# Another order for the front of an attention, Fourier-mixing and MLP kernel: loads, key jobs, sums and the first norm in other slots

### What does this kernel compute?

```python
B, H, S, D = 4, 8, 576, 64
scores = q @ k.transpose(0, 1, 3, 2) / sqrt(D)             # fp32, H = 8 heads
mask = (rel >= 0) & (rel < 64)                             # rel = query row - key row
attn = softmax(where(mask, scores, -1e9))                  # rows of 576
x = (attn @ v).transpose(0, 2, 1, 3).reshape(B, S, 512)

u = x + real(fft(fft(x, axis=1), axis=2))                  # mixing over rows and channels
un = (u - mean(u)) / sqrt(var(u) + 1e-6)
x = u + relu(un @ w_ch1) @ w_ch2                           # 512 -> 2048 -> 512

h = relu(x.T @ w_tok1) @ w_tok2                            # 576 -> 256 -> 576 over rows
u = x + h.T
out = u + relu(u @ w2_ch1) @ w2_ch2                        # 512 -> 1536 -> 512
```

### What does the change do?

Nothing that is computed changes. Moved are:

- On the load queue: queries and keys of the first four tiles are issued ahead of the first values; the mask goes behind the second tile's; the table of the row transform goes ahead of the last of these loads, the channel table to the end. Each of these gets its own semaphore, so PE starts on the identity alone. First MLP weights are loaded 3 to 4 tiles later and split one batch later.
- On POOL: the channel table is split in the sixth tile's slot, not ahead of all tiles.
- On PE: key transposes go directly behind the probability transposes, ahead of transforms; the first norm's transposes go one slot earlier.
- Key copies out of PSUM: for tiles 0 to 8 on DVE in place of ACT; for later tiles on ACT, ahead of the next tile's exponentials, not behind.
- The first MLP block's norm: statistics, square root and scaling one tile earlier, so that one tile's exponentials come after the square root.

```diff
             load_qk(0)
-            sp.dma_start(ident[:, :], ident_d).then_inc(const_in, 16)
-            sp.dma_start(mask[:, :, :], mask_d).then_inc(const_in, 16)
+            sp.dma_start(ident[:, :], ident_d).then_inc(ident_in, 16)
             load_qk(1)
+            sp.dma_start(mask[:, :, :], mask_d).then_inc(mask_in, 16)
+            load_qk(2)
+            load_qk(3)
             sp.wait_ge(cleared, 1)
             load_v(0)
-            load_qk(2)
-            for t in range(1, NT):
-                load_v(t)
-                if t + 2 < NT:
-                    load_qk(t + 2)
+            load_qk(4)
+            load_v(1)
             load_qk(5)
+            load_v(2)
+            sp.dma_start(seq_raw[:, :, :, :], dft_seq_d).then_inc(seq_in, 16)
+            load_qk(6)
+            load_v(3)
+            load_qk(7)
+            load_v(4)
             sp.dma_start(mirror[:, :, :], mirror_d).then_inc(mirror_set, 16)
-            sp.dma_start(seq_raw[:, :, :, :], dft_seq_d).then_inc(tables_in, 16)
-            load_qk(6)
-            sp.dma_start(ch_raw[:, :, :], dft_ch_d).then_inc(tables_in, 16)
-            load_qk(7)
+            sp.dma_start(ch_raw[:, :, :], dft_ch_d).then_inc(ch_in, 16)
...
-                if n == 6:
+                if n == 9:
                     load_w1(sp, w1a, NF1 // 4, 0)
-                if n == 9:
+                if n == 13:
                     load_w2_part(sp, 0)
...
-            pool.wait_ge(tables_in, 32)
+            pool.wait_ge(seq_in, 16)
             for j in range(KT):
                 split(seq_raw[:, j, :, :], seqh[:, j, :, :], seql[:, j, :, :], tables_ready)
-            for c in range(FT):
-                split(ch_raw[:, c, :], chh[:, c, :], chl[:, c, :], tables_ready)
-            pool.wait_ge(mirror_set, 16)
...
-                if t in (2, 3) and b == 1:
+                if t in (2, 3) and b == 2:
                     for j in range(2 * (t - 2), 2 * (t - 2) + 2):
                         split_w1(j, NF1 // 4, NF1 // 4)
-                if t in (2, 3) and b == 2:
+                if t in (2, 3) and b == 3:
                     split_w2(t - 2, 0)
                 if t == 4:
                     fold_end(b)
                     even(b, 1)
+                if n == NT:
+                    pool.wait_ge(ch_in, 16)
+                    for c in range(FT):
+                        split(ch_raw[:, c, :], chh[:, c, :], chl[:, c, :], tables_ready)
+                    pool.wait_ge(mirror_set, 16)
...
             scores(0)
-            for n in range(2, 4):
-                for half in range(2):
-                    transpose_qk(n, half)
+            for half in range(2):
+                transpose_qk(2, half)
             for n in range(TILES):
                 b, t = divmod(n, NT)
                 if n + 1 < TILES:
                     scores(n + 1)
+                if n == 0:
+                    for half in range(2):
+                        transpose_qk(3, half)
...
                 if n == TILES - 1:
-                    flip(mC, 0, 0, 0, bank=2)
+                    flip(mC, 0, 0, 1, bank=2)
...
                 transpose_probs(n)
+                if n + 4 < TILES:
+                    transpose_qk(n + 4, 1)
...
-                if n + 4 < TILES:
-                    transpose_qk(n + 4, 1)
-            flip(mC, 0, 0, 1, bank=2)
+                if n == TILES - 2:
+                    flip(mC, 0, 0, 0, bank=2)
...
-            for n in range(4):
+            for n in range(3):
                 copy_q(n)
-                copy_k(n)
             probs(0)
+            copy_q(3)
...
                 copy_probs(n)
+                if K_APART <= n + 4 < TILES:
+                    copy_k(n + 4)
...
                 probs(n + 1)
-                if n == TILES - 2:
+                if n == TILES - 3:
                     deviation(0, 0)
-                if n + 4 < TILES:
-                    copy_k(n + 4)
...
+            copy_k(0)                     # DVE from here on
+            copy_k(1)
+            dve.wait_ge(mask_in, 16)
             masked(0)
             maximum(0)
+            copy_k(2)
             for n in range(TILES - 1):
                 b, t = divmod(n, NT)
                 masked(n + 1)
                 if t < 3 and b >= 2:
                     combine(b - 2, t)
+                if n == 0:
+                    copy_k(3)
                 maximum(n + 1)
...
                 if t == 1 and b >= 1:
+                    eo_low(b - 1, 1)
                     eo_low(b - 1, 0)
                 if n >= 1:
                     normalise(n - 1)
+                if n + 4 < K_APART:
+                    copy_k(n + 4)
                 if t == 0 and b >= 1:
                     odd(b - 1, 0)
                     eo_low(b - 1, 2)
-                    eo_low(b - 1, 1)
...
-                if b == LAST and t in (0, 1, 2):
-                    prepare(0, 0, t)
-                if b == LAST and t == 3:
-                    prepare(0, 0, 3)
+                if n == TILES - 4:
+                    for s_ in range(4):
+                        prepare(0, 0, s_)
+                if n == TILES - 2:
+                    prepare(0, 0, 5)
+                    prepare(0, 0, 6)
+                    prepare(0, 0, 7)
             y_low(LAST - 1, 4)
-            prepare(0, 0, 5)
-            prepare(0, 0, 6)
-            prepare(0, 0, 7)
```

More of the change, by code:

```diff
@@ L181, in build @@
         ps = ctx.enter_context(nc.psum_tensor("ps", [P, 8, 512], F32))
-        const_in = sem("const_in")
+        ident_in = sem("ident_in")
+        mask_in = sem("mask_in")
         mirror_set = sem("mirror_set")
@@ L188, in build @@
         passed = sem("passed")
-        tables_in = sem("tables_in")
+        seq_in = sem("seq_in")
+        ch_in = sem("ch_in")
         w1_in = [sem(f"w1_in{n}") for n in range(4)]
@@ L643, in product @@
                 return mm(out_, lhs[1], rhs[0], start=False, stop=last)
-            pe.wait_ge(const_in, 32)
+            pe.wait_ge(ident_in, 16)
             pe.wait_ge(cleared, 1)
@@ L750, in seq @@
                 if n == 0 and b == 0:
-                    pe.wait_ge(tables_ready, KT + FT)
+                    pe.wait_ge(tables_ready, KT)
                 seq_part(b, n, (2, 1, 0))
@@ L757, in channels @@
                 released(pe, b, sin_)
+                if b == 0 and j == 0:
+                    pe.wait_ge(tables_ready, KT + FT)
                 rows = K_ROWS[j]
@@ L1038, in _ @@
             flip_hi(act, mC, 0, 0, 0, bank=2)
+            flip_hi(act, mC, 0, 0, 1, bank=2)
             copy_probs(TILES - 1)
-            flip_hi(act, mC, 0, 0, 1, bank=2)
             z_sine(LAST - 1, 0)
@@ L1146, in _, with copy_k @@
             dve.sem_inc(cleared, 1)
-            dve.wait_ge(const_in, 32)
             half = C // 2 + 1
+            def copy_k(n):
+                t, rows = n % NT, ROWS[n % NT]
+                dve.wait_ge(k_flipped, n + 1)
+                nc.vector.tensor_copy(kT[:, :, WIN + P * t:WIN + P * t + rows],
+                                      ps[:, k_bank(n), :].rearrange("p (a b) -> p a b", b=P)[:, :, 0:rows]).then_inc(k_copied, 1)
             def masked(n):
@@ L1310, in _ @@
             normal(0, 0, 2)
+            flip_lo(mC, 0, 0, 1, bank=2)
             odd(LAST, 1)
-            flip_lo(mC, 0, 0, 1, bank=2)
             eo_low(LAST, 2)
```

### What does the profiler show before the change?

The page is one execution under the profiler, slowest core; times in us unless marked ns, Lnnn a source line. Parts: engine busy times, 40 slices in busy tenths (PEclk is TensorE's granted clock), DMA queues, the critical chain, the costliest instruction groups (busy, mean ns, idle before and its releaser), DMA issues.

```text
span 964.1 us, 14431 instructions
## 1 busy us (share of the span) xinstructions
PE 920.3 (95%) x5744; PEld 823.3 (85%) x5744; DVE 327.0 (34%) x580; ACT 233.6 (24%) x543; POOL 170.5 (18%) x192
## 2 busy tenths in 40 slices
PE   5978887999999999999999999989999999999997
PEld 4767776988998999999999998879999999999996
DVE  2667687436222222222222232551212222221211
ACT  3866665223111111111111112221111111111110
POOL 0446462936200000000000494000000000000000
PEclk9989999999999999999999999999999999999999
DMA  9998435242200100100200535761010101010000
GB/s 200 241 210 182 132 91 155 96 152 67 66 1 1 66 1 1 66 1 1 66 1 33 172 116 173 247 212 53 1 66 1 65 0 65 0 66 1 33 1 33
DMA packets 113358, 75.49 MB, mean 78 GB/s; under 512 B 75857, under 2 KB 90897, under 8 KB 113301
## 3 DMA queue, kind: packets, MB, share of 16 engines
q1 hardware_dynamic: 112660, 72.59, 27.6%
q0 software_dynamic: 640, 2.10, 0.6%
HBM read 55.78 MB, written 18.88 MB: 77 GB/s over the span
## 4 chain that ended last, share of the span: by engine, by line
PE 88%; ACT 3%; DMA 2%; SPq 2%; issue 2%; POOL 1%; DVE 1%; DVEq 0%; ACTq 0%; POOLq 0%
PE ps L641 27%; PE ps L643 27%; PE ps L642 27%; PE ps L659 2%; ACT sc L963 2%; PE ps L713 1%; PE ps L726 1%; PE ps L679 1%; PE ps L702 1%; DMA ch_raw<-in_dft_ch 1%; DMA ubE<-u_out 1%; ACT pT L972 1%; SPq L345 1%; SPq L355 1%; DMA k_in<-in_k 1%
## 5 line engine op out<-in xcount | busy, mean ns | idle before, releaser
L1344 DVE SCALAR_TENSOR_TENSOR hl<-ps,hh 128x384 fp32r<-128x384 f32 x168 | 93.6, 557 | 426.9 <-ACT hh L1079 426.9
L641 PE MATMUL ps<-unh,w1h 128*128 128x384 f32 x672 | 229.6, 342 | 1.5 <-DVE unl L1269 1.4
L643 PE MATMUL ps<-unh,w1l 128*128 128x384 f32 x672 | 226.7, 337 | 0.0
L642 PE MATMUL ps<-unl,w1h 128*128 128x384 f32 x672 | 225.9, 336 | 0.0
L1079 ACT ACTIVATE hh<-ps 128x384 fp32r<-128x384 f32 x168 | 82.7, 492 | 518.6 <-PE ps L643 518.6
L643 PE MATMUL ps<-w2h,hl 128*128 128x512 f32 x504 | 199.4, 396 | 0.0
L642 PE MATMUL ps<-w2l,hh 128*128 128x512 f32 x504 | 199.0, 395 | 0.0
L641 PE MATMUL ps<-w2h,hh 128*128 128x512 f32 x504 | 196.1, 389 | 0.0
L641 PEld LDWEIGHTS ps<-unh,w1h 128*128 128x128 f32 x672 | 126.5, 188 | 8.0 <-issue 1.9
L642 PEld LDWEIGHTS ps<-unl,w1h 128*128 128x128 f32 x672 | 126.4, 188 | 5.0
L643 PEld LDWEIGHTS ps<-unh,w1l 128*128 128x128 f32 x672 | 126.2, 188 | 0.0
(11 more groups left out here) (120 smaller groups left out, 916.2 us busy)
## 6 DMA issues: line engine op xcount, KB each, us to landing
w_raw<-in_moe_w_ch SPq DMA_DIRECT2D x56, 256.0 KB, 3.9
v_in<-in_v SPq DMA_DIRECT2D x28, 256.0 KB, 4.7
xt<-x_out SPq DMA_DIRECT2D x20, 256.0 KB, 3.3
ub<-u_mid SPq DMA_DIRECT2D x6, 768.0 KB, 4.6
x_out<-ub SPq DMA_DIRECT2D x6, 768.0 KB, 3.6
q_in<-in_q SPq DMA_DIRECT2D x16, 256.0 KB, 4.8
k_in<-in_k SPq DMA_DIRECT2D x16, 256.0 KB, 4.9
yd<-x_out SPq DMA_DIRECT2D x16, 256.0 KB, 4.2
```

What stands on the lines that cost most here:

```text
L641: mm(out_, lhs[0], rhs[0], start=first, stop=False)
L642: mm(out_, lhs[0], rhs[1], start=False, stop=False)
L643: return mm(out_, lhs[1], rhs[0], start=False, stop=last)
L1344: nc.vector.scalar_tensor_tensor(hl_[:, j % 2, :], ps[:, j % 2, 0:BLK], 0.0, hh_[:, j % 2, :].bitcast(F32), ALU.max, ALU.subtract)\
```

### What were the times without the change?

| what | before |
|---|---|
| device time, median of 3 (lowest to highest) | 966.17 us (965.55 to 969.57) |
| profiled execution: its time, its span | 965.91 us, 964.1 us |
| busy over the span: PE, DVE, ACT, POOL | 920.3, 327.0, 233.6, 170.5 us |
| PE busy, 0 to 60 us | 42.45 of 60 us |
| PE busy, 60 to 150 us | 78.68 of 90 us |
| PE busy, 150 to 170 us | 13.78 of 20 us |
| PE busy, 170 to 200 us | 30.00 of 30 us |
| DVE busy, 40 to 50 and 50 to 60 us | 8.73 and 8.27 of 10 us |
| DMA moved, 10 to 40 us, in three stretches of 10 us | 215, 248 and 253 GB/s |

### What happened to the run time?

Run time went down by 0.88%.

The changed kernel took 959.93 us (median of 11 runs, 955.95 to 964.83) beside 968.89 us of the kernel before (median of 11, 965.05 to 970.40). The two medians differ by 8.96 us; the recorded ratio of 0.9912, with a 95% interval of 0.9891 to 0.9933, makes it about 8.5 us. Forecast were 957 us against 966.2, 9 us. The profiled execution of the changed kernel is the longest of its 11 (964.83 us, span 963.0 us), so its span is no measure of the change; its single waits are.

The account below looks back on a forecast made before the run. Only the front, the first 165 us, was to gain: PE idles some 35 us there, mostly in PE-ACT-DVE latencies, and is gapless behind it. Savings of 13 us less 4 us took 966.2 to 957 us, range 948 to 965 us.

Parts of the forecast that it names:

- the key jobs: In the front, query transposes waited 6.5 us in six pieces for key copies behind exponentials; 3.5 us counted as saved.
- the norm: PE's 4.8 us wait for the first norm, including a 1.28 us table load, hidden one tile earlier: worth 3.5 us.
- The start: Second tile's scores begin at about 16.5 us, not 20.45 us, with fourth-tile transposes behind them and loads ahead: 4 us sooner.
- the loads: Loads at about 250 GB/s may keep some of the gain at the kernel's beginning; no size of its own given.
- The channel table: In the front, its split no longer holds up POOL's folding, for which ACT idled 1.78 us: 2 us counted.
- the copies: Nine key copies of about 0.56 us move to DVE, already busy between 40 and 60 us: some 2.5 us lost.
- loading the exponentials' table again: Behind the first norm's square root, ACT must reload the exponentials' table: about 1.3 us lost.

### Why was the prediction right in its sum, and wrong in its terms?

The forecast was 957 us, 9 us faster; measured were 959.93 us, about 8.5 us faster. The range held it. That the sum came so close is luck: the key jobs brought more than was counted, the norm was a loss where a gain was counted, and the parts measured one by one do not add up to the whole.

**The main cause of the gain is the late key jobs.** From the tenth tile on, the key transposes stand directly behind the probability transposes on TensorE, and the key copy on ScalarE stands ahead of the next tile's exponentials. Moved alone in the kernel before, they took the time from 967.84 to 962.79 us (ratio 0.9948). Put back alone in the changed kernel, they took it from 960.71 to 966.44 us. The stretch from the eighth to the eighteenth tile's scores is 69.70 to 69.86 us in every kernel that has them and 74.64 to 76.13 us in every one that has not. The clock does not explain it: the faster kernel of either pair has, over its runs, the slightly lower mean granted clock (0.985 against 0.986, and 0.986 against 0.988).

The forecast had this mechanism, a wait for a key copy behind 2.46 us of exponentials: in one round that copy ended 3.14 us after the probability copies in the old order and 0.50 us after them in the new one. But the forecast counted only 3.5 of the 6.5 us of waits, since "PE has other work in part of that". The step was too small: the waits were already idle time, and the values, the transform and the probability transposes stood behind the waiting transposes in PE's own list. From the eleventh to the eighteenth tile's scores TensorE is busy 45.33 us in the kernel before and 45.32 us in the changed one, while the stretch shrinks from 51.23 to 46.52 us. Of the 6.5 us, 5.05 us came through to the end when the jobs were moved alone; in the changed kernel one other wait of 1.9 us, ahead of probability transposes between the eighth and the eleventh tile, has come up in their place.

**The start was right at the place and wrong at the end.** The forecast had the second tile's scores at 16.5 us and counted 4 us; they start at 16.27 us against 20.45 us before. But by the eighth tile the changed kernel stands at 54.87 and 53.24 us in its two traces, the kernel before at 53.15 us. The step that failed is that an early start is kept, of which the forecast took off next to nothing for the loads. In the changed kernel TensorE waited 8.0 us in five pieces for queries and keys, against 3.2 us in two before, the longest 4.50 us. In the first 60 us the kernel before moves 12.96 MB and the changed one 12.60 MB:

The DMA summary of the first 60 us, kernel before:

```profile
DMA packets 43236, 12.96 MB, mean 216 GB/s; under 512 B 42718, under 2 KB 42846, under 8 KB 43230
```

The same of the changed kernel:

```profile
DMA packets 41808, 12.60 MB, mean 210 GB/s; under 512 B 41290, under 2 KB 41418, under 8 KB 41802
```

So the loads come at the same pace, and an engine that starts sooner waits for them later. That the loads pace the stretch is read from these rows; no run with fewer bytes was made. The clock may have a part too: in the five traces with the new load order the eighth tile starts at 51.27, 51.91, 53.02, 53.24 and 54.87 us, and the granted clock up to there is 0.97, 0.97, 0.94, 0.94 and 0.91. The two are not told apart. The order of the loads made no difference clear of noise: put back alone, the time was 963.03 us against 960.71 us, with overlapping intervals, and the second tile's scores still started at 17.77 us.

**The channel table.** ACT's 1.78 us of waiting for POOL's folding is gone, as forecast, but in the same stretch ACT waits for transposes that wait for loads; the 2 us were not found as a term of their own. The whole early part (load order, first transposes, early key copies on VectorE, table split) brought 2.9 us alone (964.91 against 967.84 us). The forecast had 6 us for the start and the table, less 2.5 us for the copies: the difference was nearly right, the terms were not told apart. Even the 2.9 us may be the clock's: the mean granted clock of these runs is 0.9909 against 0.9865, so some 8.5 us less at the lower level (2 x 0.0044 x 966). At the price read below, 5.3 us for 13.6 us, that is about 3.3 us, an estimate.

**The norm was forecast with the wrong sign.** The forecast counted 3.5 us for the earlier norm, less 1.3 us for loading the exponentials' table again. With the norm's slots alone put back the kernel took 956.08 us (four runs), 4.6 us less than the changed one (960.71 us). Two steps failed. First, the wait was not hidden but cut in two: TensorE waits 2.6 us for the scaled rows and 1.9 us for the copy of the first transposes, 4.5 us against 4.8 us before, and four pieces of statistics in one slot delay a masking, so that a transform waits 1.75 us where it waited 0.92 us. VectorE in the changed kernel at that place:

```profile
132.20 1.87 DVE L1238 BATCH_NORM_STATS2 st<-ub 128x6 f32<-128x512 f32 x3
133.39 0.68 DVE L1238 BATCH_NORM_STATS2 st<-ub 128x6 f32<-128x512 f32 x1
134.21 0.31 DVE L1245 BATCH_NORM_AGGREGATE st<-st 128x2 f32<-128x6 f32 x3
134.55 0.17 DVE L1247 TENSOR_SCALAR st<-st 128x3 f32<-128x3 f32 x1
134.63 1.23 DVE L1173 TENSOR_TENSOR sc<-ps,mask 128x1024 f32<-128x1024 f32 x1
```

Secondly, and larger, the clock, which the forecast did not have. The stage from the eighteenth tile to the MLP takes 40.79, 40.99 and 40.80 us in three of four traces with the moved norm, where the granted clock between 130 and 170 us is down to 0.75 to 0.84; in the fourth, with 0.89 and then 1.00, it takes 35.50 us. In none of the four traces with the norm in its old slots is it over 37.37 us. So by the traces the slots themselves are worth nothing, and three of the four traces with them have stretches at the lower clock that cost 5.3 us. The runs point the same way, for each has its mean granted clock on record: the four with the norm's slots put back have 0.990 to 0.996, the 17 of the changed kernel 0.982 to 0.993, with a mean of 0.988. At like clock the two kernels are close: the changed kernel's six runs at 0.990 and 0.991 took 957.50 to 960.10 us, the three at 0.990 to 0.992 with the slots put back 955.40 to 959.85 us. So the slots cost 4.6 us, and most of that seems to go with the clock; four runs are few for the share. The reload of the exponentials' table is there as forecast, 1.28 us; the Trainium skill (ScalarE: Activation LUTs, section "Table sets: the hidden batching unit") has the exponential and the square root in different sets, each change a load, and the trace agrees with two loads of 1.28 us.

**What stays open.** The parts do not add: key jobs alone 0.9948, early part alone 0.9968, and both together without the moved norm 0.9872, some 4 us more than their sum. The loss by the norm is about 1 us by the medians, within noise, where the key jobs are put back (0.9978 with it, 0.9968 without, on two occasions). How much of its time each kernel spends at the lower clock is part of the difference. The mean granted clock is 0.986 over 34 runs of the kernel before, 0.985 with the key jobs alone, 0.991 with the early part alone, 0.992 with both (four runs) and 0.988 with the moved norm beside them; these means leave out the start, as shown further below. Within one kernel the time goes with it: with the late key jobs put back, the five runs at 0.982 to 0.986 took 967.22 to 969.84 us and the six at 0.990 to 0.994 took 961.67 to 966.12 us. A single trace can mislead here: that of the kernel before has 0.994, nearly the highest of its runs, the first of the changed kernel 0.983, nearly the lowest. Whether the clock makes up the missing 4 us is not shown. Why the clock falls more often with the moved norm is also open: TensorE's two waits around it were 1.45 and 1.75 us; in the kernel before, which kept 1.00 there, they were 2.78 and 0.92 us.

### What carries over to other kernels?

An operation that waits at the head of an in-order engine's list holds up the independent work behind it, and most of its wait reaches the end (here 5 of 6.5 us): look for the small job (here a copy of 0.6 us) that stands behind a long one on the releasing engine and put it ahead. A gain at the start of a stretch that loads pace can be given back later, so read it where the stretch ends. Time each moved part by itself: here one part lost 4.6 us, nearly what another won (5.05 us), and the sum hid it. Where the clock differs between runs, read each run's clock before a single trace is taken for the kernel.

### What did the runs show of the hardware?

TensorE's granted clock fell to its lower level (1.2 of 2.4 GHz) within the front in all eight traces, for stretches that differ between executions of the same program. The granted clock of a stretch or run leaves out the start, where TensorE is slow in every trace: the profile gives 1.00 from 20 to 30 us in the kernel before, but the 32 products of the second tile's scores took 1.99 us there, and 1.10 us at 16.27 us in the changed kernel. From 130 to 145 and from 145 to 170 us it was 0.77 and 0.80 in one trace of the changed kernel and 0.89 and 1.00 in another, and the stage was 5.29 us longer in the first. Worked out from these shares, the first had 16.9 us at the lower level (2 x 0.23 x 15 + 2 x 0.20 x 25) and the second 3.3 us, so 13.6 us more at half speed cost 5.3 us. TensorE is idle 9.1 us of the stage in both (busy 31.68 of 40.79 us and 26.41 of 35.50 us), so the 5.3 us are products that ran longer. In that first trace TensorE had waited 1.45 and 1.75 us before it fell:

```profile
128.19 1.06 PE L719 MATMUL ps<-ident,sc 128*128 128x128 f32 x8 [1.45 <-issue]
...
136.57 0.42 PE L647 MATMUL ps<-seqh,eoh_end 65*128 65x322 f32 x1 [1.75 <-DVE tq L1230]
...
139.14 0.47 PE L648 MATMUL ps<-seql,eoh_end 65*128 65x322 f32 x1
```

A product of that form takes 0.47 us there and 0.31 us at the full clock (kernel before, 147.52 us).

The Trainium skill (TensorE: Matmul & The Clock Gate, section "Terms") prices such a stretch at its time multiplied by the share that is withheld; by that rule 13.6 us would cost about 6.8 us, an estimate, and the traces show 5.3 us.
